# Attention with six score banks: value products in spare columns, one value run per couple, outputs written by ScalarE

### What does this kernel compute?

```python
def _attn_ref(q, k, v):              # q, k, v: (2, 8, 1152, 64)
    q_pool = q.reshape(B, H, S // 2, 2, D).mean(axis=3)      # 576 queries
    scores = scale * np.matmul(q_pool, k.transpose(0, 1, 3, 2))
    scores = scores - np.max(scores, axis=-1, keepdims=True)
    attn = np.exp(scores)
    attn = attn / (np.sum(attn, axis=-1, keepdims=True) + 1e-09)
    return np.matmul(attn, v)

x = attn_out.transpose(0, 2, 1, 3).reshape(B * S, H * D)     # (1152, 512)
x = _moe_ref(x, ...)       # 8 experts, the best one for each row
return _moe2_ref(x, w_in, w_out)     # h * tanh(softplus(h)), then w_out
```

### What does the change do?

There are now six score banks, two full sets. At step s TensorE computes all three chunks of tile s+2. The value products of a couple are one run, in the step in which its first half was, into columns 384 to 511 of the third chunk's bank of that step's set; `pvT` is gone. A step with values has two score chunks ahead of them and the third behind VectorE's copy of them; a step without has one chunk ahead of the first transposes and two behind the second. Preparations now stand in three steps of a head (two of them with two units): one unit ahead, in the third bank, and one behind, in `turn[1]`. ScalarE, not VectorE, writes the scaled output, out of `turn[1]`.

```diff
-        score_banks = ctx.enter_context(nc.psum_tensor("score_banks", [P, 5, 512], F32))
-        scores = [score_banks[:, 2:5, :], score_banks[:, 0:3, :]]
+        score_banks = ctx.enter_context(nc.psum_tensor("score_banks", [P, 6, 512], F32))
+        scores = [score_banks[:, 3:6, :], score_banks[:, 0:3, :]]
...
-                groups.append(((a, a + 1), step, step + 1, step + 2))
+                groups.append(((a, a + 1), step, step, step + 1))
...
+        def third_bank(s):
+            return scores[s % 2][:, chunk_order[s % 2][NC - 1], :]
+        def values_bank(k):
+            return third_bank(groups[k][1] % SB)[:, KC:KC + P]
...
+        head_units = {1: (0, 1), 2: (2,), 4: (3, 4)}
+        last_units = {1: (0, 1), 2: (2,), 4: (3, 4), 6: (5, 6), 8: (7, 8)}
...
@@ TensorE, one step @@
                     pe.wait_ge(exp_done, g + 1)
-                    if not (final and s == SB - 1):
-                        qk((s + 1) % SB, 2, first and s + 1 < TPH)
+                    if ahead_unit is not None:
+                        turn_unit(ahead_unit, third_bank(s))
...
-                            qk((s + 2) % SB, 0, first and s + 2 < TPH)
-                            qk((s + 2) % SB, 1, first and s + 2 < TPH)
+                            score(0)
+                            if values:
+                                score(1)
...
+                    if values:
+                        if ahead_unit is not None:
+                            pe.wait_ge(prep_copied, units_done + 1)
+                        pv_begin(values[0], it - values[1])
+                        pv(values[0], values_bank(values[0]))
...
                         pe.wait_ge(pt_copied_act, 2 * g)
-                    last = turn_p(s, 0)
+                    turn_p(s, 0).then_inc(p_turned, 1)
+                    if values and next_tile:
+                        pe.wait_ge(o_copied, GB * (it - values[1]) + values[0] + 1)
+                        score(2)
...
+                    last = turn_p(s, 1)
                     if out_of:
-                        last = turn_o(out_of[0], it - out_of[1], turn[0])
+                        last = turn_o(out_of[0], it - out_of[1], turn[1])
                     last.then_inc(p_turned, 1)
...
-                    if group is not None:
-                        if begins:
-                            pv_begin(group, it - ago)
-                        pv(group, n)
+                    if next_tile and not values and not begin:
+                        score(1)
+                        if ahead_unit is not None:
+                            pe.wait_ge(prep_copied, units_done + 1)
+                        score(2)
                     pe.wait_ge(pt_copied_dve, g + 1)
...
                     turn_p(s, 2).then_inc(p_turned, 1)
-                    if last_head or i < PREPS:
+                    if behind_unit is not None:
                         pe.wait_ge(pt_copied_act, 2 * g + 1)
...
+                        turn_unit(behind_unit, turn[1])
...
@@ ScalarE, one step @@
+                    if ahead_unit is not None:
+                        act.wait_ge(prep_turned, units_done + 1)
+                        copy_unit(ahead_unit, third_bank(s))
...
                         exp((s + 1) % SB, g + 1)
...
                         copy_p(s, g, 1)
+                    if out_of and not (first and out_of[1]):
+                        write_x(out_of[0], it - out_of[1])
                     copy_p(s, g, 2)
...
@@ VectorE, one step @@
-                    if not (final and s == SB - 1):
-                        max_rest((s + 1) % SB, g + 1)
...
+                    if values and next_tile:
+                        max_first((s + 2) % SB, g + 2)
+                    if values and not (final and values[0] == GB - 2):
+                        end_group(values[0], it - values[1])
                     dve.wait_ge(p_turned, NC * g + 1)
                     dve.tensor_copy(probT[:, pt_of[s], 0:KC], turn[0][:, 0:KC]).then_inc(pt_copied_dve, 1)
-                    if out_of and not (first and out_of[1]):
-                        write_x(out_of[0], it - out_of[1], turn[0])
...
+                    if next_tile:
+                        if not values:
+                            max_first((s + 2) % SB, g + 2)
+                        max_rest((s + 2) % SB, g + 2)
```

More of the change, by code:

```diff
@@ L489, in at_step, with values_at @@
             return None
+        def values_at(s, first):
+            found = at_step(s, 1)
+            return None if first and found and found[1] else found
         def buffers(n):
@@ L891, in qk, with pv @@
                     last.then_inc(qk_done, 1)
-            def pv(k, n, bank=pvT):
+            def pv(k, bank):
                 tiles = groups[k][0]
@@ L914, in pv_begin @@
                     pe.wait_ge(v_landed[k // GH], 16 * B * (it + 1))
[L915 to L919, removed]
             def turn_p(s, c):
@@ L939, in pe_body @@
                     last_head = final and s >= TPH
[L941 to L944, removed]
+                    values = values_at(s, first)
                     out_of = at_step(s, 3)
@@ L947, in pe_body, with score, turn_unit @@
                         out_of = None
+                    begin = first and s == 0
+                    ahead_unit, behind_unit = prep_units(i, last_head)
+                    units_done = preps_before(h, i, last_head)
+                    def score(order):
+                        qk((s + 2) % SB, order, first and s + 2 < TPH)
+                    def turn_unit(n, bank):
+                        if last_head:
+                            pe.wait_ge(x_written, GH * (NH - 2))
+                            for d in range(DT - 1):
+                                last = pe.transpose(bank[:, d * P:(d + 1) * P], x_tok[:, n, d * P:(d + 1) * P], ident[:, :])
+                            last.then_inc(prep_turned, 1)
+                            return
+                        par = (s // TPH + 1) % 2
+                        if n < 2:
+                            pe.wait_ge(q_summed, 2 * h + 1 + n)
+                        elif n == 2:
+                            landings = it + 1 if s < TPH else it + 2
+                            pe.wait_ge(k_landed[par], 16 * B * (landings if par else landings - 1))
+                        prep_turn(par, n, bank)
                     pe.wait_ge(exp_done, g + 1)
-                    if not (final and s == SB - 1):
-                        qk((s + 1) % SB, 2, first and s + 1 < TPH)
+                    if ahead_unit is not None:
+                        turn_unit(ahead_unit, third_bank(s))
                     if next_tile:
@@ L967, in pe_body @@
                         turn_last_d(0)
-                    if first and s == 0:
+                    if values:
[3 more added lines that the diff above has]
+                        pv(values[0], values_bank(values[0]))
+                    if begin:
                         pe.wait_ge(first_ready, FIRST_CHUNK0)
@@ L982, in pe_body @@
-                    turn_p(s, 1).then_inc(p_turned, 1)
-                    if first and s == 0:
+                    if begin:
                         pe.wait_ge(first_ready, FIRST_UNITS)
-                        qk(2, 0, True)
-                        qk(2, 1, True)
+                        pe.wait_ge(first_copied, WHOLE_Q)
+                        qk(1, 2, True)
+                        for order in range(NC):
+                            score(order)
                     if final and s == SB - 1:
@@ L995, in pe_body @@
                     pe.wait_ge(pt_copied_dve, g + 1)
-                    if out_of:
-                        pe.wait_ge(x_written, GB * (it - out_of[1]) + out_of[0] + 1)
                     turn_p(s, 2).then_inc(p_turned, 1)
-                    if last_head or i < PREPS:
+                    if behind_unit is not None:
                         pe.wait_ge(pt_copied_act, 2 * g + 1)
[L1001 to L1014, removed]
+                        if out_of:
+                            pe.wait_ge(x_written, GB * (it - out_of[1]) + out_of[0] + 1)
+                        turn_unit(behind_unit, turn[1])
@@ L1269, in copy_p, with write_x @@
                                ).then_inc(pt_copied_act, 1)
+            def write_x(k, it):
+                tiles = groups[k][0]
+                col = bass.ds((HB * it + k // GH) * DH, DH)
+                act.wait_ge(rinv_done, GB * it + k + 1)
+                for n, t in enumerate(tiles * (3 - len(tiles))):
+                    rows = slice(0, P) if len(tiles) == 2 else slice(n * TAIL, (n + 1) * TAIL)
+                    last = act.activation(x_tok[rows, t % TPH, col], turn[1][rows, KC + n * DH:KC + (n + 1) * DH], ACT.Copy,
+                                          scale=rinv[rows, t:t + 1])
+                last.then_inc(x_written, 1)
             def act_body(it, first, final):
@@ L1274, in act_body, with copy_unit @@
                     copy_ahead = first and s == 0
```

(31 more changed lines are left out.)

65 lines of the change are left out of this document (29 added, 36 removed).

### Where does the old version spend its time?

The page is one execution under the profiler, slowest core; times in us unless marked ns, Lnnn a source line. Parts: engine busy times, 40 slices in busy tenths (PEclk is TensorE's granted clock), DMA queues, the critical chain, the costliest instruction groups (busy, mean ns, idle before and its releaser), DMA issues.

```text
span 677.2 us, 14740 instructions
## 1 busy us (share of the span) xinstructions
PE 665.2 (98%) x5135; PEld 593.5 (88%) x5135; DVE 504.7 (75%) x1180; ACT 409.8 (61%) x839; POOL 92.1 (14%) x136
## 2 busy tenths in 40 slices
PE   8999999999999999999999999999999999999996
PEld 6889898989898999579999999999998988899995
DVE  4777777777777777676666676676999998887873
ACT  5767676666666666554656475666676655445542
POOL 6714050505041200220000000000000000101001
PEclk9999999999999999999999999999999999999999
DMA  7679969898989510469990752041200000001001
GB/s 178 158 218 260 250 147 240 193 244 199 244 192 248 118 29 6 176 230 386 400 384 22 278 199 84 15 156 57 83 0 1 1 0 1 32 16 47 1 0 47
DMA packets 95351, 93.83 MB, mean 139 GB/s; under 512 B 41920, under 2 KB 70976, under 8 KB 94784
## 3 DMA queue, kind: packets, MB, share of 16 engines
q1 hardware_dynamic: 91536, 84.39, 43.0%
q10 hardware_dynamic: 2320, 4.00, 2.0%
q0 software_dynamic: 1440, 4.72, 1.8%
HBM read 59.80 MB, written 16.78 MB: 113 GB/s over the span
## 4 chain that ended last, share of the span: by engine, by line
PE 89%; DVE 5%; ACT 2%; issue 1%; DMA 1%; POOL 0%; ACTq 0%; DVEq 0%
PE score_banks L1163 14%; PE pvT L904 12%; PE turn L924 12%; PE score_banks L1193 11%; PE score_banks L1178 10%; PE score_banks L875 5%; PE score_banks L876 5%; PE score_banks L1215 4%; PE pvT L1215 4%; PE turn L1215 4%; PE score_banks L881 2%; PE turn L825 2%; PE turn L1141 1%; PE turn L1150 1%; PE score_banks L1078 1%
## 5 line engine op out<-in xcount | busy, mean ns | idle before, releaser
L1263 ACT ACTIVATE prob<-score_banks,nmax 128x1152 f32<-128x1152 f32 x72 | 88.0, 1222 | 51.9 <-DVE nmax L1529 51.9
L924 PE MATMUL turn<-ident,prob 128*128 128x128 f32 x648 | 102.4, 279 | 0.6 <-DVE probT L1585 0.6
L1163 PEld LDWEIGHTS score_banks<-xsT,w_slot 128*128 128x128 f32 x832 | 94.7, 192 | 2.0 <-issue 1.0
L1163 PE MATMUL score_banks<-xsT,w_slot 128*128 x832 | 95.1, 275 | 0.7 <-ACT xsT L1397 0.7
L1268 ACT ACTIVATE probT<-turn 128x384 f32<-128x384 f32 x144 | 69.9, 487 | 35.4 <-PE turn L924 35.4
L924 PEld LDWEIGHTS turn<-ident,prob 128*128 128x128 f32 x648 | 75.1, 141 | 15.0 <-issue 11.0
L904 PE MATMUL pvT<-probT,v_sb 128*64 128x128 f32 (+1 forms) x1404 | 85.9, 269 | 0.0
L904 PEld LDWEIGHTS pvT<-probT,v_sb 128*64 128x64 f32 x1404 | 69.5, 137 | 11.8 <-issue 11.8
L1750 DVE TENSOR_TENSOR w_lo<-w_slot,w_hi 128x512 fp32r<-128x512 f32 x104 | 69.1, 688 | 3.3 <-ACT w_hi L1423 3.2
L875 PE MATMUL score_banks<-kT,qT 128*128 128x384 f32 x192 | 70.7, 368 | 0.2
L1519 DVE TENSOR_REDUCE nmax_part<-score_banks 128x1 f32<-128x768 f32 x72 | 68.3, 948 | 2.7 <-PE score_banks L876 2.5
(11 more groups left out here) (261 smaller groups left out, 1334.6 us busy)
## 6 DMA issues: line engine op xcount, KB each, us to landing
w_slot<-moe_w SPq DMA_DIRECT2D x16, 2048.0 KB, 17.1
slots_dram<-zeros SPq DMA_DIRECT2D x8, 1472.0 KB, 10.6
raw_k<-k SPq DMA_DIRECT2D x16, 288.0 KB, 6.7
v_sb<-v SPq DMA_DIRECT2D x16, 288.0 KB, 4.9
w_in_sb<-moe_w_in SPq DMA_DIRECT2D x2, 2048.0 KB, 7.7
w_out_sb<-moe_w_out SPq DMA_DIRECT2D x2, 2048.0 KB, 9.2
raw_q<-q SPq DMA_DIRECT2D x14, 256.0 KB, 3.6
qT<-q_hi SPq DMA_DIRECT2D x28, 128.0 KB, 2.3
```

Of the source, the lines that this page charges most:

```text
L924: last = pe.transpose(bank[:, j * P:(j + 1) * P], prob[:, s % 2, c * KC + j * P:c * KC + (j + 1) * P], ident[:, :])
L1163: last = pe.matmul(h1_bank[f % 4][:, 0:P], w1_e[:, d, f * P:(f + 1) * P], xsT[:, d, bass.ds((t % XS_RING) * P, P)], start=(d == 0), stop=( ...
L1263: act.activation(prob[:, s % 2, :].rearrange("p (c n) -> p c n", c=NC), scores[s % 2][:, :, 0:KC], ACT.Exp, bias=nmax[:, s:s + 1], accum_o ...
```

### How long did it take before?

| what | value |
|---|---|
| median of 3 runs | 677.47 us |
| span of the profiled execution | 677.2 us |
| the profiled execution's own time | 677.2 us by its span; timed apart from it 677.13 to 677.7 us |
| TensorE matmul busy | 665.2 us (98%), 5135 instructions |
| TensorE weight load busy | 593.5 us (88%) |
| VectorE busy | 504.7 us (75%) |
| ScalarE busy | 409.8 us (61%) |
| granted TensorE clock | 9 tenths or more in all 40 slices |

### What was predicted before the run?

The prediction took TensorE to bound the attention. Fewer gaps (-10.9 us) and new waits (+10.8, +0.8, +5.2, +3 us) summed to +8.9 us, 686.4 us, predicted as 686 us with a range of 673 to 692 us.

### Did it help?

Change in run time: +4.1%.

The changed kernel takes 704.95 us (median of 4 runs, 704.74 to 705.68), 27.5 us more than the 677.47 us before: a ratio of 1.0408, 95% interval 1.0393 to 1.0424. The span of its profiled execution is 703.0 us. That is outside the forecast range of 673 to 692 us, on the side that was forecast.

What follows compares the result with a forecast made beforehand.

Steps and rivals of the forecast that it cites:

- third score chunk waits for the copy of the values: Behind value runs, the chunk shares the values' bank and waits 0.13 us for VectorE's copy in 40 steps: 5.2 us.
- The gaps: Around value runs in attention: halving the runs takes away 64 idle gaps of 0.17 us, 10.9 us off.
- Score products taken out from between two hand-overs: In steps without values, only two of six score products stay before TensorE needs the transposes' bank again, so it waits.
- The step that failed first: First transposes after chunk 2: TensorE comes at 0.63 us, bank free at 1.08 us; 0.45 us in 24 steps, 10.8 us.
- preparations as free filling: In the 8 steps where a preparation fills in, about 0.1 us of the wait is left: 0.8 us.
- The estimate of 0.1 us for what was left: Copies needed by the next transposes and next value run come late: 0.1 us for 32 couples, 3 us.
- The strongest way to the other side: In attention, TensorE finds every bank free and only the gaps go: 666.6 us; chance of faster 0.2.

Runs made afterwards that it cites:

- best reordered version: Changed kernel with banks in turn, preparations ahead, chunk 0's transposes and the tail tile's output turned before the value run, chunks 1 and 2 together: 676.44 us.

### Why the prediction had the direction and missed the size

The change made the kernel 27.5 us slower because TensorE, which before never waited in the steady heads (from 30 us on) for another engine between transposes, score products and value products, now does so 15 times in a head: 4.9 us of waits in a head of 35.8 us, against the 1.4 us that fewer gaps around the value products give back. All but 0.7 us of them are for ScalarE's copies out of PSUM.

The account of one head of the changed kernel (200.83 to 236.65 us), from the starts of the weight loads in its timeline, beside what was forecast for it (the forecast's terms over 8 heads, divided by 8):

| term, us in a head | forecast | measured |
|---|---|---|
| gaps around value runs that go | -1.36 | -1.36 (17 gaps of 0.17 before, 9 after) |
| first transposes wait for ScalarE's copy of chunk 2 | 1.35 | 2.45 (0.60, 0.60, 1.25) |
| what a preparation behind the transposes leaves of a wait | 0.10 | 0.96 (it waits itself, 0.48 twice) |
| third score chunk waits for the copy of the values | 0.65 | 0.74 (0.15 five times) |
| value runs and other transposes wait for copies | 0.38 | 0.74 (value runs: 0.25 to 0.50, less the gap of 0.17, five times) |
| sum | +1.1 | +3.5 |

The head itself became 3.3 us longer (35.82 against 32.55 us); six transposes behind a wait take 0.64 us and not 0.75 us, three times in a head, which makes up the rest. Over 8 heads 3.3 us are 26 us, and the two profiled executions lie 25.8 us apart.

- **The gaps: right.** The forecast said that a value run costs 0.17 us of idle time on either side and that 64 of these go, 10.9 us. Cutting the value runs of the kernel before in two added 126 gaps in the stretch of its profile that was counted, and 21.7 us.
- **Score products taken out from between two hand-overs: right in kind.** The forecast said that TensorE would come to the bank before ScalarE had emptied it. Moving only the two score chunks behind the transposes, in the kernel before, cost 18.5 us and brought waits of 0.55 us. Putting one chunk back ahead in the changed kernel gave 4.4 us.
- **The step that failed first: one wait of 0.45 us for each of the 24 steps, 1.35 us in a head; measured were 2.45 us.** The number of waits was right, three in a head, and their length was not. The 0.45 us were 0.10 us short by themselves: the forecast had the bank free 1.08 us after the transposes of chunk 2 start and TensorE there after 0.63 us, and with only the score chunks moved it was 1.13 and 0.58 us. Another 0.05 us is the queue on ScalarE: after the change chunks 1 and 2 are transposed together in steps with values, their copies come one behind the other, and the wait is 0.60 us; with the two kept apart it was 0.55 us. The largest part is behind the third step of a head, where ScalarE's write of an output, which the change had moved there, comes between the two copies: 1.25 us. With the write put behind the copy this wait was 0.60 and 0.20 us. This was to be seen in the diff: the write stands ahead of the copy of chunk 2 in ScalarE's program.
- **The step that failed worst in proportion: preparations as free filling.** The forecast let a preparation behind the transposes of chunk 2 fill the next wait and left 0.1 us. The next wait is gone, as it said, but the preparation takes the bank of chunk 1, whose copy has only just begun, and waits 0.48 us itself, twice in a head. With all preparations ahead of the score chunks, and none behind, the kernel was 6.1 us faster; with one behind each of five steps it was 7.4 us slower.
- **The estimate of 0.1 us for what was left: too low.** Value runs wait 0.25 to 0.50 us (0.67 us at the start of the head) instead of a gap of 0.17 us, most where a preparation's copy stands before them: the change put preparations into the bank that the values are written to.
- **The order behind the value run mattered more than any size in the sum.** Exchanging the third score chunk and the transposes of chunk 1, which do not depend on each other, gave 12.1 of the 27.5 us back. The forecast charged 0.13 us for the wait of that chunk, which was about right (0.15 us), and took the order as it was: it did not ask what starting chunk 1 later does to ScalarE's copies and to the preparation.
- **The strongest way to the other side** was that every copy comes early and only the gaps go, 666.6 us. No run of these came near it. In the best reordered version, with six banks, one value run and ScalarE's writes, TensorE hardly waits for copies, and it takes 676.44 us, 0.2% less than before. Its gaps came to 10.8 us (30 to 283 us) where they were 22.2 us, so most of the gain is spent elsewhere. Waits for the exponential, ahead of score products and preparations, are 2.8 us of that, and one more switch from transposes to score products in a couple is about 3 us, an estimate from 32 times 0.09 us. The rest was not traced.

What the Trainium skill says in "Perfetto Trace Analysis", section "Optimization Strategy", agrees with this trace: gaps that repeat on the engine that should be busy "can mean there isn't enough SBUF/PSUM for the next tile to be allocated". Here the program gives six banks to scores and two to transposes, and the repeated gap of 0.60 us ends when a transposing bank is empty. With the same two banks used in turn, and preparations ahead, the kernel was 6.2 us faster than with the preparations ahead alone.

What stays open is how the 12.1 us of the exchanged order divide. In one head of that version, 1.59 us shorter, the preparations' waits of 0.96 us and the third chunk's of 0.74 us are gone and the first transposes wait 0.31 us less, while new waits of 1.17 us for VectorE's copy have come up; all of it changed in the same run. Nor was a third bank for transposes tried.

### What carries over to other kernels?

Where TensorE is always busy, count for each bank how much other work stands between handing it to the engine that copies it out and needing it again, in every kind of step and not in one plain step; a change that collects work into one long run takes that filling away from the steps between. When several results are copied out by one engine in program order, the wait is for the last copy of the queue, so what is put ahead of it can be paid by TensorE in full (here a write of 0.62 us made a wait of 0.60 us into 1.25 us). An edit can show nothing alone and count once another wait is out of the way (0.7 us and 6.2 us here for the banks used in turn), so look in the trace for the wait that took the place of the one removed before giving up a cause.

### What was not expected of the hardware?

- The idle time around value products (64-column weights) does not depend on the length of the run: 0.17 us with 8, 16, 20 or 36 products (only behind the run of a tail tile it is 0.07 us), and none is seen between transposes and score products.
- A score product of 384 columns that follows transposes is followed by the next after 0.26 us, against 0.17 us inside a row of them. By that the number of switches is a cost; no run changed it alone.
- ScalarE's copies of 128x384 take 0.49 us in the records, but two in a row take 0.87 us, so a queued copy adds 0.38 us and not 0.49 us.
